# TensorE's opening order, the closing order of ScalarE and VectorE, and the last stores of a two-layer feed-forward kernel

## The edit

In the opening, TensorE's unread matmuls are 5 + 13 + 2 after the first nine, instead of 2 + 2 + 14 + 2 + 3 + 1, and the transposes, values and first steps of the four early attention blocks stand in another order. `down(0, 0)` moves from step 2 to step 3 and `down(0, 1)` from step 3 to step 4, beside `down(0, 2)`. In the closing steps of layer 2, ScalarE does `reciprocal_guess(END - 1)` and `mish_hi(END - 3)` ahead of `exp_step(END)`, and `mish_hi(END - 2)` ahead of `reciprocal_guess(END)`; VectorE's `w_step(END)` and `den_step(END)` come later. In the last `down`, all low products come later by the high products of one or two output blocks. The last four results are copied out of PSUM by ScalarE (0 and 2) and VectorE (1 and 3), where ScalarE did all four.

```diff
--- before.py
+++ after.py
@@ -233,7 +233,9 @@
 
             if T < NT:
                 return (y_act, y_dve)[d % 2], 2 * T + d // 2 + 1
-            return y_act, 2 * NT + KD * (T - NT) + d + 1
+            if T < 2 * NT - 1:
+                return y_act, 2 * NT + KD * (T - NT) + d + 1
+            return (y_act, y_dve)[d % 2], (2 * NT + KD * (NT - 1), 2 * NT)[d % 2] + d // 2 + 1
 
         @block.sync
         def _(sp):
@@ -449,20 +451,21 @@
                     col = slice(d * P, (d + 1) * P)
                     return sums[:, d, 0:width(T)], down_hi[:, f // 2, f % 2, col], down_lo[:, f // 2, f % 2, col]
 
+                def lo_product(d):
+                    y, w_hi, _ = of(d)
+                    return nc.tensor.matmul(y, w_hi, gl, start=False, stop=True)
+
                 pe.wait_ge(g_hi_done, KF * T + f + 1)
                 for d in range(KD):
                     y, w_hi, w_lo = of(d)
                     nc.tensor.matmul(y, w_hi, gh, start=False, stop=False)
                     nc.tensor.matmul(y, w_lo, gh, start=False, stop=False)
-                    if d == 1:
+                    if d == 2:
                         pe.wait_ge(g_ready, KF * T + f + 1)
-                        for early in (0, 1):
-                            y, w_hi, w_lo = of(early)
-                            nc.tensor.matmul(y, w_hi, gl, start=False, stop=True).then_inc(y_ready, 1)
-                    if d == 2:
-                        nc.tensor.matmul(y, w_hi, gl, start=False, stop=True).then_inc(y_ready, 1)
-                    if d == 3:
-                        nc.tensor.matmul(y, w_hi, gl, start=False, stop=True).then_inc(down_done, 1)
+                        lo_product(0).then_inc(y_ready, 1)
+                        lo_product(1).then_inc(y_ready, 1)
+                lo_product(2).then_inc(y_ready, 1)
+                lo_product(3).then_inc(down_done, 1)
 
             def hold_clock(count):
                 for _ in range(count):
@@ -471,11 +474,10 @@
             pe.wait_ge(warm_zero, 1)
             hold_clock(WARM_UP)
             att_scores(0, 0)
-            hold_clock(2)
             att_scores(1, 1)
-            hold_clock(2)
+            hold_clock(5)
             att_scores(2, 2)
-            hold_clock(14)
+            hold_clock(13)
             pe.wait_ge(ident_done, 1)
             att_transpose(0, 0)
             att_scores(3, 3)
@@ -485,25 +487,27 @@
             pe.wait_ge(centred, 4)
             hold_clock(2)
             att_values(1, 1)
-            hold_clock(3)
             first_steps_hi(0, 0)
             first_steps_lo(0, 0)
             first_steps_hi(1, 0)
             first_steps_lo(1, 0)
             first_steps_hi(0, 1)
+            att_transpose(2, 2)
             first_steps_hi(1, 1)
-            att_transpose(2, 2)
-            hold_clock(1)
             att_transpose(3, 3)
+            first_steps_lo(0, 1)
             att_values(2, 2)
-            first_steps_lo(0, 1)
             first_steps_lo(1, 1)
             att_values(3, 3)
-            for d in (2, 3):
-                first_steps_hi(0, d)
-                first_steps_lo(0, d)
-                first_steps_hi(1, d)
-                first_steps_lo(1, d)
+
+            first_steps_hi(0, 2)
+            first_steps_hi(1, 2)
+            first_steps_lo(0, 2)
+            first_steps_hi(0, 3)
+            first_steps_lo(0, 3)
+            first_steps_lo(1, 2)
+            first_steps_hi(1, 3)
+            first_steps_lo(1, 3)
             for T in range(2 * NT):
                 lag = LAG1 if T < NT else LAG2
                 for f in range(KF):
@@ -520,8 +524,14 @@
                     if T == NT and f < LAG2:
                         if f < LAG1:
                             down(T - 1, KF + f - LAG1)
-                    elif step >= lag:
-                        down((step - lag) // KF, (step - lag) % KF)
+                    elif step >= lag and step != 2:
+
+                        if step == 3:
+                            down(0, 0)
+                        if step == 4:
+                            down(0, 1)
+                        if step > 3:
+                            down((step - lag) // KF, (step - lag) % KF)
                     if step in TRANSPOSE_AT:
                         att_transpose(TRANSPOSE_AT[step])
             for f in range(KF - LAG2, KF - 1):
@@ -679,15 +689,15 @@
             mish_hi(END - 4)
             exp_step(END - 1)
             reciprocal_guess(END - 2)
-            exp_step(END)
             reciprocal_guess(END - 1)
             mish_hi(END - 3)
+            exp_step(END)
+            mish_hi(END - 2)
             reciprocal_guess(END)
-            mish_hi(END - 2)
             mish_hi(END - 1)
             mish_hi(END)
-            for d in range(KD):
-                y_out(2 * NT - 1, d)
+            y_out(2 * NT - 1, 0)
+            y_out(2 * NT - 1, 2)
 
         @block.vector
         def _(dve):
@@ -902,12 +912,12 @@
             den_step(END - 1)
             mish_step(END - 3)
             newton_step(END - 2)
-            w_step(END)
             tanh_step(END - 2)
-            den_step(END)
             residual_step(END - 1)
             mish_lo(END - 3)
+            w_step(END)
             mish_step(END - 2)
+            den_step(END)
             newton_step(END - 1)
             tanh_step(END - 1)
             mish_lo(END - 2)
@@ -918,6 +928,7 @@
             tanh_step(END)
             mish_step(END)
             mish_lo(END)
+            y_out(2 * NT - 1)
 
 
 def kernel(q, k, v, moe_w_in, moe_w_out, moe_s, moe_b, moe2_w_in, moe2_w_out):
```

## The program it belongs to

```python
scores = scale * np.matmul(q_c, k_c.transpose(0, 1, 2, 4, 3))
scores = scores - np.max(scores, axis=-1, keepdims=True)
attn = np.exp(scores)
attn = attn / (np.sum(attn, axis=-1, keepdims=True) + 1e-09)
out = np.matmul(attn, v_c)
...
h = x @ w_in                                   # layer 1
r = np.maximum(h, 0.0)
g = s * (r * r) + b
return (g @ w_out).astype(np.float32)
...
h = x @ w_in                                   # layer 2
sp = np.where(h > 20.0, h, np.log1p(np.exp(np.minimum(h, 20.0))))
g = h * np.tanh(sp)
return (g @ w_out).astype(np.float32)
```

## The kernel as it stood

| what | value |
|---|---|
| time, median of 3 runs | 839.24 us (839.21 to 839.29) |
| the profiled execution: its time, its span | 839.34 us, 837.5 us |
| TensorE matmul (PE) busy | 831.4 us, 99% of the span |
| VectorE (DVE) busy | 541.1 us, 65% |
| ScalarE (ACT) busy | 355.1 us, 42% |
| chain that ended last, on PE | 98% |
| PE busy in 0 to 4, 12 to 16, 16 to 20 and 24 to 28 us | 2.55, 3.55, 3.83 and 3.92 of 4.00 us |
| PE busy from 28 to 824 us | all of it |
| PE busy in 824 to 828 and 828 to 832 us | 3.58 and 3.71 of 4.00 us |
| PE busy in 832 to 837.5 us | 2.35 of 5.50 us |

### One profiled run, no edit

How to read it: one execution, slowest core, us unless ns; L and a number is a source line. 1 busy time by engine, 2 the same in 40 slices (tenths; PEclk the granted TensorE clock), 3 DMA queues, 4 the chain that set the end, 5 groups by cost and what they waited for, 6 DMA issues and landing times.

```text
span 837.5 us, 12387 instructions
## 1 busy us (share of the span) xinstructions
PE 831.4 (99%) x5097; PEld 701.4 (84%) x5097; DVE 541.1 (65%) x922; ACT 355.1 (42%) x619; POOL 6.2 (1%) x10
## 2 busy tenths in 40 slices
PE   8999999999999999999999999999999999999998
PEld 7788888888998888888888888888888888888897
DVE  6756654335546343345558888877887778777886
ACT  4534342223323222333454545544464446444554
POOL 2000000000000000000000000000000000000000
PEclk9999999999999999999999999999999999999999
DMA  9432211001111100012220000100010001000100
GB/s 340 177 117 87 101 38 38 8 32 38 40 39 38 38 14 1 1 47 86 94 76 1 26 25 1 51 1 0 1 51 0 1 1 39 12 2 1 50 2 27
DMA packets 16985, 36.45 MB, mean 44 GB/s; under 512 B 1696, under 2 KB 7584, under 8 KB 16928
## 3 DMA queue, kind: packets, MB, share of 16 engines
q1 hardware_dynamic: 16928, 35.66, 12.4%
HBM read 30.93 MB, written 4.72 MB: 43 GB/s over the span
## 4 chain that ended last, share of the span: by engine, by line
PE 98%; DVE 1%; ACT 0%; issue 0%; DVEq 0%; ACTq 0%
PE sums L437 16%; PE sums L439 16%; PE sums L438 16%; PE pre L417 16%; PE pre L419 15%; PE pre L418 15%; PE pre L370 1%; PE pre L340 1%; PE pre L352 1%; PE pre L469 1%; DVE acts L724 0%; DVE row_max L721 0%; PE pre L390 0%; PE pre L384 0%; PE pre L385 0%; PE sums L370 0%
## 5 line engine op out<-in xcount | busy, mean ns | idle before, releaser
L437 PE MATMUL sums<-g_hi,down_hi 128*128 128x512 f32 (+1 forms) x636 | 236.1, 371 | 0.7 <-DVE g_lo L788 0.7
L439 PE MATMUL sums<-g_hi,down_lo 128*128 128x512 f32 (+1 forms) x636 | 234.4, 369 | 0.0
L438 PE MATMUL sums<-g_lo,down_hi 128*128 128x512 f32 (+1 forms) x636 | 234.4, 369 | 0.0
L417 PE MATMUL pre<-x_hi,up_hi 128*128 128x512 f32 (+1 forms) x632 | 233.7, 370 | 0.1
L419 PE MATMUL pre<-x_hi,up_lo 128*128 128x512 f32 (+1 forms) x632 | 232.4, 368 | 0.0
L418 PE MATMUL pre<-x_lo,up_hi 128*128 128x512 f32 (+1 forms) x632 | 232.3, 368 | 0.0
L775 DVE SCALAR_TENSOR_TENSOR area<-area,s_col 128x512 f32<-128x512 f32 (+1 forms) x80 | 56.0, 700 | 196.3 <-ACT area L581 196.0
L581 ACT ACTIVATE area<-pre 128x512 f32<-128x512 f32 (+1 forms) x80 | 44.3, 554 | 231.3 <-PE pre L419 229.5
L437 PEld LDWEIGHTS sums<-g_hi,down_hi 128*128 128x128 f32 x636 | 119.9, 188 | 21.4 <-DVE g_lo L788 0.9
L439 PEld LDWEIGHTS sums<-g_hi,down_lo 128*128 128x128 f32 x636 | 119.9, 188 | 20.1
L438 PEld LDWEIGHTS sums<-g_lo,down_hi 128*128 128x128 f32 x636 | 119.9, 189 | 19.5
(11 more groups left out here) (85 smaller groups left out, 560.0 us busy)
## 6 DMA issues: line engine op xcount, KB each, us to landing
area<-qk_dram SPq DMA_DIRECT2D x16, 512.0 KB, 3.8
area<-w_in_dram SPq DMA_DIRECT2D x12, 512.0 KB, 3.5
area<-w_out_dram SPq DMA_DIRECT2D x10, 512.0 KB, 3.4
out_dram<-acts SPq DMA_DIRECT2D x16, 256.0 KB, 2.4
area<-v_dram SPq DMA_DIRECT2D x15, 256.0 KB, 4.0
acts<-w_out_dram SPq DMA_DIRECT2D x6, 512.0 KB, 4.6
acts<-w_in_dram SPq DMA_DIRECT2D x4, 512.0 KB, 5.2
acts<-qk_dram SPq DMA_DIRECT2D x2, 512.0 KB, 5.2
```

Of the source, the lines that this page charges most:

```text
L417: nc.tensor.matmul(y, w_hi, xh, start=d == 0, stop=False)
L437: nc.tensor.matmul(y, w_hi, gh, start=f == 0, stop=False)
L438: nc.tensor.matmul(y, w_hi, gl, start=False, stop=False)
L439: last = nc.tensor.matmul(y, w_lo, gh, start=False, stop=f == KF - 1)
```

## Measured

The kernel needs nearly the same time, 0.15% less.

The changed kernel takes 838.06 us (median of 22 runs, 837.58 to 839.53), the kernel before 839.43 us in its 22 runs beside it: 1.37 us less, ratio 0.9985, 95% interval 0.9979 to 0.9991. The profiled execution has a span of 836.2 us (before 837.5 us). Against the prediction's base of 839.24 us the forecast was 1.6 us less, within 0.2% of the time before; the measured 1.37 us is 0.16%, and 838.06 us lies in the stated range of 837.1 to 838.3.

What follows compares the result with a forecast made beforehand. TensorE was taken to bound the kernel. Opening terms summed to 1.3 us, up to 1.6, and the tail to 0.1, at most 0.3; together 1.4 to 1.8, so 1.6 off 839.24: 837.6 us, range 837.1 to 838.3.

Steps and rivals of the forecast that it cites:

- What TensorE's queue saves in the opening moves the end by as much: Opening to end: TensorE never idles from 28 to 824 us, so its queue's saving reaches the end undiminished.
- The three unread matmuls ahead of the first step: Opening, behind the second block's values: three unread matmuls leave TensorE's queue, saving about 0.6 us.
- The fourth unread matmul (0.25) and the wait of 0.17 for the copied transposes: Opening: one more unread matmul goes, 0.25 us; real matmuls fill the 0.17 us wait for the transposed probabilities.
- The hole before the first ordinary step: End of opening: 0.23 us hole closes, as the first block's sum is complete five matmuls before the second's.
- Extra switches of matmul shape cost about 0.1: Opening, new order: extra switches of matmul shape on TensorE take back about 0.1 us.
- VectorE passes some 0.15 on: Opening: second block's scores go out sooner; VectorE, which idled 0.17 us for them, passes on some 0.15 us.
- Moving the first `down` costs nothing: Early steps: moving the first down step costs no TensorE time and relieves ScalarE and VectorE, full there.
- The tail, forecast 0.1 us: Closing steps: last down starts about 0.35 us earlier, but first copied result sets the end; 0.1 gained, 0.3 at most.
- The fall of TensorE's clock with fewer unread matmuls: Opening pause: clock falls, several us of matmuls at half pace, about 840.5 us; chance of slower 0.04.
- The likeliest value of 837.6: Whole kernel: predicted time 837.6 us, 1.6 us off 839.24.
- where the waits overlap less: Opening's sum: allowance raising its 1.3 us saving to as much as 1.6 us.

## Afterwards

### Why the prediction was right, and which of its terms were not

**The main cause.** The kernel became 1.37 us faster because TensorE reaches its uninterrupted stretch of ordinary steps sooner. Its opening holds three unread matmuls fewer on its path (0.54 us) and an order in which real matmuls fill what were waits (0.60 us). With the new opening alone the kernel took 838.34 us, 1.23 less than before, while the new tail alone took 839.58 us, the time of before. In the traces the stretch from the second attention block's values to the first ordinary `up` falls from 9.95 to 8.80 us in all five kernels with the new opening (8.79 to 8.81) and stays at 9.94 with the old opening and only the tail changed. None of TensorE's matmuls is shown to wait from there to the closing steps, so each 0.1 us of it reaches the end.

**"What TensorE's queue saves in the opening moves the end by as much": right.** From the first ordinary `up` to the first store's issue it is 809.26 us before and 809.28 us with the new opening alone.

**The three unread matmuls ahead of the first step, forecast 0.6 us: right, 0.06 too large.** Without these three and the one between the transposes, the kernel before took 838.95 us, 0.62 less (the interval reaches from 1.3 less to 0.2 more), and the stretch fell by 0.55. The three account for it: the first transpose of the third block comes 3.03 us after the second block's values instead of 3.57.

**The fourth unread matmul (0.25) and the wait of 0.17 for the copied transposes: right together, as one term, and too small.** Removing the matmul alone bought nothing: ScalarE's copy was the limit, and the wait grew from 0.17 to 0.34. Putting real matmuls between and behind the transposes closed the wait as well. The transposes and what stood around them until the next values took 1.38 us; after the change the two groups of transposes cost 0.36 us each, 0.72, and the rest is real work that was due anyway. That is 0.66 us against the forecast of 0.42.

**The hole before the first ordinary step, 0.23: right.** The last first-step matmul and the first ordinary one are now 0.23 us apart instead of 0.46. Its weight load waited 0.50 us for ScalarE's rectified first block and still waits 0.26: the matmul starts 1.14 to 1.16 us behind the last one of the first block's sum in both kernels, and in the new order five matmuls fill that time instead of four. The first block's sum is complete four matmuls before the second's, not five as the forecast counted, and that is just enough.

**"Extra switches of matmul shape cost about 0.1": wrong size.** More changes between large and small matmuls cost time, as forecast. The two products of high parts that now stand between two groups of transposes take 18.15 - 17.61 = 0.54 us instead of 2 x 0.23, and the two low products that now stand alone between groups of small matmuls take 0.41 and 0.44 instead of 0.66 for the pair: 0.08 + 0.19 = 0.27 us. The four terms measured so far give 0.54 + 0.66 + 0.23 - 0.27 = 1.16 us, and the traces show 1.15.

**"VectorE passes some 0.15 on": wrong.** VectorE's second maximum moved from 7.49 to 7.42 and the second block's values from 14.75 to 14.68; with the old opening and only the tail changed they stood at 7.43 and 14.68 too. The step that failed is taking the 0.17 us that VectorE idled before this maximum as time to be had. Where the second maximum has no such wait it starts 1.51 to 1.53 us behind the first, with either opening; before, it started 1.59 behind. So VectorE's own work left 0.07 to gain, and not 0.17, and sending the second block's scores ahead of the unread matmuls gained nothing that can be told from one execution to the next.

**Moving the first `down` costs nothing: right, and it brings nothing.** Put back at step 2, it starts at 27.20 us without a wait, and the kernel took 838.18 us, 1.42 less than before, as little different from the changed kernel as two sets of runs are. The relief of ScalarE and VectorE buys no time.

**The tail, forecast 0.1 us: right by the traces, with its reason.** With the tail alone changed the time was that of before, and 0.1 us is below what the times can show; the distances show it. The forecast had most of the 0.71 us wait gone and some 0.5 back one step later; the wait is now one of 0.32, the last `down` starts 0.36 us earlier behind the first ordinary `up` (807.69 instead of 808.05), but the first store is issued only 0.12 earlier. The 0.24 between is the two matmuls that now stand ahead of the first low product. The stores are issued back to back for 1.79 us from the first copied result in every kernel, and the end follows the first issue by 3.5 to 3.6 us. Two checks bear this out: with the last `down` in its old order the first store came 0.25 us earlier (837.90 us, 1.67 less than before), and with all four copies back on ScalarE the issues took the same 1.79 us (838.08 us, 1.52 less than before). So the closing order of ScalarE and VectorE brings 0.36 us and the new order of the last `down` gives 0.24 of it back.

**The fall of TensorE's clock with fewer unread matmuls: did not come.** The granted clock is 1.00 from 14 to 34 us in both kernels, and the 512-column matmuls of the opening keep their pace of 0.23 us.

**The likeliest value of 837.6 was 0.46 below the 838.06 measured.** The step that failed is the last one of the sum. The terms as listed gave 1.3 + 0.1 = 1.4 us, and 1.37 was measured. The 1.6 came from adding an allowance "where the waits overlap less", and no such thing was there. The measured base was also 0.19 us above the one forecast from. That the listed terms come so near is partly luck. For the opening they gave 1.30 against the 1.15 of the traces: 0.15 of VectorE that was nothing, 0.17 too little for the changes of shape and 0.06 too much for the unread matmuls were partly covered by 0.24 too little on the transposes.

On busy time: TensorE's busy time fell by 1.0 us (831.4 to 830.4) where the span fell by 1.3 us. The Trainium skill, Perfetto Trace Analysis, section Identifying the Most-Contended Engine, says that the occupancy of matmuls is no good measure of how near a kernel is to its limit, because they are pipelined. This trace agrees: of the 0.23 us lost before the first ordinary step only 0.07 lies outside a busy row, because the matmul before it, which began at 24.24, is shown until 24.63. The four unread matmuls that are gone (0.64 us for three, 0.26 for the fourth) had counted as busy too.

### What to carry to other kernels

Where one engine runs without a pause from some point to the end, count its starting order in start-to-start distances up to that point; a gap filled with work that is due anyway comes back, less what the new order itself costs (here 0.27 us where large matmuls came to stand between small ones), while taking a filler out where another engine is the limit only lengthens the wait. When several stores close a kernel on one queue, find what the first store waits for and put that first: here a second copying engine was worth nothing, and having the first result 0.24 us earlier brought the first store, and by the trace the end, forward by as much. The Trainium skill, DMA: Bandwidth & Descriptors, section Issuing engines are not separate DMA queues, says that issuing from several engines saves only the issuing sequencer's time; in this tail that time is 1.79 us for four stores and lies on the path: the end follows the first store by 3.6 us in all eight traces, wherever the later results stand. No run here tried to split it.

### What the runs showed that I had not expected

**The labelled wait of a matmul is shorter than what it costs.** The profile gives 0.71 us of idle time before the fourth last `down` of the kernel before, counted from the modelled end of the matmul before. At the pace of 0.12 us the row was due at 827.42 and came at 828.29: 0.87 lost. In the kernel after, 0.32 is labelled and 828.17 - 827.69 = 0.48 lost. In the opening, 0.17 was labelled and 19.70 - 19.29 = 0.41 lost, if the transposes take the 0.36 us that they take when a matmul follows at once. On VectorE it was the other way: 0.17 was labelled before its second maximum and 0.07 lost (1.59 instead of 1.52 behind the first). Distances between starts, set against the same distance without a wait, give the size.

**A lone matmul between small ones is dear.** A 512-column matmul takes 0.44 us start to start instead of 0.23 between two groups of 64x64 matmuls, and 0.41 between a group of transposes and one of 64x64. The first of several takes 0.34 behind a group of 64x64 and 0.31 behind transposes, but the ordinary 0.22 behind three unread matmuls of 384 columns. The first matmul of the first ordinary `up` takes 0.33 to 0.34 too, behind matmuls of its own size. The rows of the weight loads have something in common here: where it costs more, the weight load starts at most 0.03 us ahead of its matmul (15.30, 17.58, 18.48, 19.54, 20.60 and 23.47 in the kernel after), otherwise 0.17 to 0.23 ahead. That the late weight load is the cause is suggested by this and not shown.

**When it comes late, the third block's load sets how early the kernel gets going.** Its scores start between 7.95 and 8.62 us in the eight traces. Up to 8.16 the second block's values start at 14.68 to 14.75 whatever the load did, 7.25 to 7.26 us behind VectorE's second maximum. In the three traces of the new opening with a later load they follow the scores at a fixed 6.43 us (8.46 to 14.89, 8.42 to 14.85, 8.62 to 15.05), so there the load and the thirteen unread matmuls behind it are the path. In the one trace with fourteen and a late load it is 6.60, one such matmul (0.17 to 0.20) more. Between these traces it moves the start of the values, and the end with it, by up to 0.37 us, more than the whole tail did. That fewer than thirteen would gain in such executions is an inference, not tried.
